# Slot tiles 3 to 12 turned by a transposing DMA of 16-bit halves, the words split and joined on GpSimd

**Profiler page.** One profiled execution on the slowest core, in us unless ns is written; L12 is line 12 of the kernel. 1 busy time (PEld: TensorE's weight loads), 2 busy tenths in 40 slices (PEclk: granted clock), 3 DMA queues, 4 the chain that ended last, 5 costly groups with the idle time before them and its releaser, 6 DMA issues.

```text
span 418.5 us, 8085 instructions
## 1 busy us (share of the span) xinstructions
PE 406.0 (97%) x2781; PEld 326.9 (78%) x2782; DVE 256.4 (61%) x430; ACT 194.8 (47%) x432; POOL 72.0 (17%) x115
## 2 busy tenths in 40 slices
PE   6898999999999999999999999999999999999997
PEld 2677777468888888888888878888888888888885
DVE  4898998699827326362128595666686646454352
ACT  1698997623736436553247554444434143213110
POOL 2687851020111100111210033100000000000000
PEclk9999999999999999999999999999999999999999
DMA  8995552434989924437130035300000000000012
GB/s 279 412 381 174 184 190 80 157 130 140 382 282 397 389 89 140 161 104 272 55 96 25 2 88 197 94 2 0 0 2 0 27 26 0 27 25 27 25 57 93
DMA packets 18334, 54.49 MB, mean 130 GB/s; under 512 B 2048, under 2 KB 2432, under 8 KB 18048
## 3 DMA queue, kind: packets, MB, share of 16 engines
q1 hardware_dynamic: 14432, 44.13, 29.2%
q0 software_dynamic: 2000, 6.56, 5.4%
q10 hardware_dynamic: 1872, 3.41, 2.1%
HBM read 40.46 MB, written 13.63 MB: 129 GB/s over the span
## 4 chain that ended last, share of the span: by engine, by line
PE 83%; DVE 6%; DMA 3%; ACT 3%; issue 2%; POOL 0%; SPq 0%; DVEq 0%; ACTq 0%; POOLq 0%
PE ps L1593 15%; PE ps L1595 15%; PE ps L1594 15%; PE ps L1738 8%; PE ps L1740 8%; PE ps L1739 8%; PE ps L1676 2%; PE ps L1617 2%; PE ps L1452 2%; DMA xin<-xd,slot_list 2%; PE ps L1433 2%; PE ps L1423 2%; DMA kfull<-k_full 2%; PE ps L1588 1%; ACT p L714 1%
## 5 line engine op out<-in xcount | busy, mean ns | idle before, releaser
L1738 PE MATMUL ps<-z_h,mix_h 128*128 128x512 f32 x144 | 56.9, 395 | 0.0
L1740 PE MATMUL ps<-z_h,mix_l 128*128 128x512 f32 x144 | 56.2, 390 | 0.0
L1739 PE MATMUL ps<-z_l,mix_h 128*128 128x512 f32 x144 | 56.2, 390 | 0.0
L1593 PE MATMUL ps<-w_h,hT_h 128*128 128x512 f32 x104 | 42.1, 405 | 0.2 <-DVE w_l L1081 0.2
L714 ACT ACTIVATE p<-s,nmax 128x120 f32<-128x120 f32 x96 | 36.5, 384 | 11.7 <-DVE nmax L948 11.7
L1081 DVE TENSOR_TENSOR w_l<-w_raw,w_h (+1 forms) x32 | 37.5, 1218 | 6.8 <-ACT w_h L765 6.8
L1595 PE MATMUL ps<-w_l,hT_h 128*128 128x512 f32 x104 | 40.7, 392 | 0.0
L1594 PE MATMUL ps<-w_h,hT_l 128*128 128x512 f32 x104 | 40.6, 390 | 0.0
L1593 PE MATMUL ps<-w_h,xT_h 128*128 128x512 f32 x96 | 38.6, 402 | 0.0
L1594 PE MATMUL ps<-w_h,xT_l 128*128 128x512 f32 x96 | 37.5, 391 | 0.0
L1595 PE MATMUL ps<-w_l,xT_h 128*128 128x512 f32 x96 | 37.5, 390 | 0.0
(11 more groups left out here) (266 smaller groups left out, 845.6 us busy)
## 6 DMA issues: line engine op xcount, KB each, us to landing
w_raw<-w SPq DMA_DIRECT2D x32, 512.0 KB, 6.2
mix_raw<-mix SPq DMA_DIRECT2D x6, 768.0 KB, 6.0
kfull<-k_full SPq DMA_DIRECT2D x8, 400.0 KB, 6.4
q_all<-q_t SPq DMA_DIRECT2D x6, 512.0 KB, 7.2
vpad<-v_pad SPq DMA_DIRECT2D x4, 768.0 KB, 8.7
xd<-x_sb SPq DMA_DIRECT2D x12, 256.0 KB, 2.9
ys<-y_sb ACTq DMA_DIRECT2D x12, 256.0 KB, 2.0
out<-o SPq DMA_DIRECT2D x11, 256.0 KB, 2.0
```

The source lines that it names most:

```text
L1593: pe.matmul(ps[:, bank, :], a_h[:, k, :], w_h[:, n, :], start=(k == 0), stop=False)
L1738: pe.matmul(ps[:, i, :], w_h, zh, start=(jb == 0 and m == 0), stop=False)
L1739: pe.matmul(ps[:, i, :], w_h, zl, start=False, stop=False)
L1740: mm = pe.matmul(ps[:, i, :], w_l, zh, start=False, stop=(jb == TPB - 1 and m == 1))
```

**Old kernel.**

- median, lowest, highest of the runs: 420.23, 420.18, 505.96 us
- span of the profiled execution (its time is not given apart from the span): 418.5 us
- PE busy: 406.0 us (97%)
- DVE, ACT, POOL busy: 256.4, 194.8, 72.0 us (61%, 47%, 17%)
- chain that ended last: PE 83%, DVE 6%, DMA 3%, ACT 3%, issue 2%
- slot tiles 3 to 12 turned in: about 97 to 217 us of the span

**Task.**

```python
a = attention(q, k, v)                       # local window 16 plus block summaries, B=2, H=8, S=768, D=64
x = a.transpose(0, 2, 1, 3).reshape(B, S, H * D)
# mixture of experts, one expert e of 8 for each token:
h = np.maximum(x[b, s] @ w1[e], 0.0)         # 512 -> 1024
out[b, s] = p[e] * (h @ w2[e])               # 1024 -> 512
# mixing stage on that output:
theta = x @ w_theta
yr = einsum('ts,bsd->btd', w_tok_r, x * cos(theta)); yi = einsum('ts,bsd->btd', w_tok_i, x * sin(theta))
u = x + yr + yi
return u + np.maximum(u @ w_ch, 0.0)
```

**Modification.** For tiles 3 to 12, GpSimd copies the gathered rows into `halves`, all low 16-bit halves first and then all high ones; a transposing DMA issued by ScalarE turns them into `xinT`, which lies where `xin` lay; GpSimd joins the halves again into `xT_raw`. That tile has the memory of `xT_l`, so the join waits until the first product of the tile before has been computed. `xT_h` and `xT_l` are then taken from `xT_raw` in SBUF in place of PSUM. The gather of a tile waits for the join of the one before. ScalarE and VectorE take the two units of a round ahead of the rounding of x.

```diff
+        xinT = nc.alloc_sbuf_tensor_at("xinT", [P, 2 * KD, P], u16, offset=at[0])
         xin = sb("xin", [P, DM])
         xT_h = sb("xT_h", [P, KD, P], f32r)
+        xT_raw = nc.alloc_sbuf_tensor_at("xT_raw", [P, KD, P], f32, offset=at[0])
         xT_l = sb("xT_l", [P, KD, P], f32r)
...
         x2_1 = nc.alloc_sbuf_tensor_at("x2_1", [P, DM], f32, offset=at[0])
+        halves = nc.alloc_sbuf_tensor_at("halves", [P, 2, DM], u16, offset=at[0])
...
+            def join_slots(t):
+
+                pool.wait_ge(xin_in, t * 16 + 16)
...
+                pool.tensor_copy(halves[:, :, :], xin[:, :].bitcast(u16).rearrange("p (c h) -> p h c", h=2)).then_inc(halves_set, 1)
+                pool.wait_ge(halves_in, t * 16 - 16 * (FIRST_TURNED - 1))
+                pool.wait_ge(m1_done, t + 1)
...
+                pool.tensor_copy(xT_raw[:, :, :].rearrange("p k n -> p (k n)").bitcast(u16).rearrange("p (k n h) -> p h k n", k=KD, h=2),
+                                 xinT[:, :, :].rearrange("p (h k) n -> p h k n", h=2)).then_inc(xTf_ready, 1)
+
+            join_slots(FIRST_TURNED)
...
-            with pool.Fori(4, n3 + 3) as t:
+            with pool.Fori(FIRST_TURNED + 1, n3 + 3) as t:
                 pool.wait_ge(xTf_ready, t)
                 pool.sem_inc(passed_pool, 1)
                 load_slots(t)
+                join_slots(t)
...
+            def turn_slots(t):
+                act.wait_ge(halves_set, t - FIRST_TURNED + 1)
...
+                act.dma_start_transpose(out=xinT[:, :, :], in_=halves[:, :, :].rearrange("p h c -> p (h c)")).then_inc(halves_in, 16)
+
+            def xT_round(t):
+                act.wait_ge(xTf_ready, t + 1)
+                act.activation(xT_h[:, :, :], xT_raw[:, :, :], ACT.Copy).then_inc(xTf_h, 1)
...
             def slot_tile(t, units=False):
                 hT_copy(t)
+                turn_slots(t + 2)
                 split(t, w2_raw, w2_h, w2_in, w2_hi)
                 relu(t + 1)
-                xT_copy(t + 2)
-                split(t + 2, w1_raw, w1_h, w1_in, w1_hi)
                 if units:
                     for i in range(PER):
                         unit(t * PER + i)
+                xT_round(t + 2)
+                split(t + 2, w1_raw, w1_h, w1_in, w1_hi)
                 y_copy(t)
...
+            def xT_rest(t):
+                dve.wait_ge(xTf_h, t + 1)
+                dve.tensor_tensor(xT_l[:, :, :], xT_raw[:, :, :], xT_h[:, :, :].bitcast(f32), ALU.subtract).then_inc(xTf_taken, 1)
...
             product1(2, pe.value_load(table[0:1, N_TILES, N_THIRD:N_THIRD + 1], min_val=0, max_val=1))
-            transpose_slots(3)
             product2(1, 0)
...
             def slot_tile(t):
                 transpose_h(t)
                 product1(t + 1, place_of(t + 1))
-                transpose_slots(t + 2)
                 product2(t, place_of(t))
```

More of the change, by code:

```diff
@@ L37 @@
 NS_MIN = B * S // P
+FIRST_TURNED = 3
 PER = 2
@@ L106, in program @@
     f32, f32r, i32, u32 = mybir.dt.float32, mybir.dt.float32r, mybir.dt.int32, mybir.dt.uint32
-    bf16, fp16 = mybir.dt.bfloat16, mybir.dt.float16
+    bf16, fp16, u16 = mybir.dt.bfloat16, mybir.dt.float16, mybir.dt.uint16
     ACT, ALU, AX = mybir.ActivationFunctionType, mybir.AluOpType, mybir.AxisListType.X
@@ L354, in program @@
         xTf_ready, xTf_taken = sem("xTf_ready"), sem("xTf_taken")
+        halves_set, halves_in = sem("halves_set"), sem("halves_in")
         m1_done, m2_done = sem("m1_done"), sem("m2_done")
@@ L664, in _ @@
             load_slots(2)
-            pool.wait_ge(xTf_ready, 3)
-            load_slots(3)
+            pool.wait_ge(xTf_ready, FIRST_TURNED)
+            load_slots(FIRST_TURNED)
+            def join_slots(t):
+                pool.wait_ge(xin_in, t * 16 + 16)
+                if not isinstance(t, int):
+                    pool.sem_inc(passed_pool, 1)
+                pool.tensor_copy(halves[:, :, :], xin[:, :].bitcast(u16).rearrange("p (c h) -> p h c", h=2)).then_inc(halves_set, 1)
+                pool.wait_ge(halves_in, t * 16 - 16 * (FIRST_TURNED - 1))
+                pool.wait_ge(m1_done, t + 1)
+                if not isinstance(t, int):
+                    pool.sem_inc(passed_pool, 1)
+                pool.tensor_copy(xT_raw[:, :, :].rearrange("p k n -> p (k n)").bitcast(u16).rearrange("p (k n h) -> p h k n", k=KD, h=2),
+                                 xinT[:, :, :].rearrange("p (h k) n -> p h k n", h=2)).then_inc(xTf_ready, 1)
+            join_slots(FIRST_TURNED)
             pool.wait_ge(table_ready, 1)
@@ L769, in xT_copy @@
                 act.activation(xT_h[:, :, :], ps[:, B_XTF, :].rearrange("p (a k) -> p a k", k=P), ACT.Copy).then_inc(xTf_h, 1)
+            def turn_slots(t):
+                act.wait_ge(halves_set, t - FIRST_TURNED + 1)
+                if not isinstance(t, int):
+                    act.sem_inc(passed_act, 1)
+                act.dma_start_transpose(out=xinT[:, :, :], in_=halves[:, :, :].rearrange("p h c -> p (h c)")).then_inc(halves_in, 16)
+            def xT_round(t):
+                act.wait_ge(xTf_ready, t + 1)
+                act.activation(xT_h[:, :, :], xT_raw[:, :, :], ACT.Copy).then_inc(xTf_h, 1)
             def relu(t, bank=B_H):
@@ L819, in _ @@
                 unit(n)
+            turn_slots(3)
             relu(2)
-            xT_copy(3)
             for n in range(PER, 2 * PER):
                 unit(n)
+            xT_round(3)
             split(3, w1_raw, w1_h, w1_in, w1_hi)
@@ L1129, in xT_copy, with hT_copy @@
                                   xT_h[:, :, :].bitcast(f32), ALU.subtract).then_inc(xTf_taken, 1)
-            def hT_copy(t, halves=range(2)):
-                for c in halves:
+            def xT_rest(t):
+                dve.wait_ge(xTf_h, t + 1)
+                dve.tensor_tensor(xT_l[:, :, :], xT_raw[:, :, :], xT_h[:, :, :].bitcast(f32), ALU.subtract).then_inc(xTf_taken, 1)
+            def hT_copy(t, parts=range(2)):
+                for c in parts:
                     dve.wait_ge(hT_hi, t * 2 + (c + 1))
@@ L1265, in slot_tile @@
                 split(t, w2_raw, w2_h, w2_l, w2_hi, w2_split)
-                xT_copy(t + 2)
-                split(t + 2, w1_raw, w1_h, w1_l, w1_hi, w1_split)
                 if units:
@@ L1270, in slot_tile @@
                         unit(t * PER + i)
+                xT_rest(t + 2)
+                split(t + 2, w1_raw, w1_h, w1_l, w1_hi, w1_split)
             def turned(n):
@@ L1321, in _ @@
                 unit(n)
-            xT_copy(3)
             for n in range(PER, 2 * PER):
                 unit(n)
+            xT_rest(3)
             split(3, w1_raw, w1_h, w1_l, w1_hi, w1_split)
```

**Predicted.** TensorE was taken to bound the stretch changed: 420.2 us, less 5.8 us of transposes, plus 5.6 us, mainly about 5 us for slower transfers in busy DMA slices, gave 420 us, range 414 to 450.

**Outcome.** The kernel now needs 7.3% more time.

With the change the kernel takes 450.35 us (median of 4 runs, 449.38 to 451.87), against 420.21 us before in the same session: ratio 1.0725, 95% interval [1.0706, 1.0744], so 30 us slower.

A forecast was written before the change was run, and what follows sets the result against it.

The forecast's parts named there:

- within 2%: Whole kernel: time stays within 2% of the 420.2 us before, chance 0.52; slower by over 2% 0.45, faster 0.03.
- TensorE loses 0.58 us of transposes in each round: TensorE, ten tiles: four slot transposes of 0.58 us a round go, 5.8 us less, 414.4 us if nothing else binds.
- The loop takes 6.8 us plus the DMA, so the DMA may take 4.9 us: Join to join, through one buffer set: 6.8 us + T must fit an 11.7 us round; just fits or misses by 1 us.
- The transposing DMA takes 4 to 6 us: Turn of the halves: T estimated from a plain 256 KB store landing in 3.0 us, half as much again or double.
- The rounds with busy DMA engines lose some 1.5 us each, about 5 us: Slices from 105 to 146 us: both loop transfers slow down, 1.5 us on each of three or four tiles, eating the gain.
- The sum's 5.6 us: Amount added back in the forecast's sum: 420.2 - 5.8 + 5.6 = 420 us.
- ScalarE issues the DMA ahead of the w2 split, a small delay: ScalarE, tiles with a new expert: the DMA issue stands ahead of the w2 split; a small delay, given no number.
- If the DMA takes 8 us or more, nine rounds at 3.1 us more give 442 us: Strongest way to the other side: loop of 14.8 us sets the round, about 442 us; slower by over 2% had 0.45.

**Why the prediction was wrong.**

The forecast was 420 us, range 414 to 450, with 0.52 on "within 2%"; the kernel takes 450.35 us. The main cause of the outcome: the change puts two transfers in series (the gather and the transposing DMA) and ScalarE's fixed order behind them between TensorE and its operands, and bulk loads share the DMA engines in just the rounds concerned. A transposing DMA that lands in 2.8 us alone took 14.0 us beside them. With the expert loads cut to an eighth and the zero fill moved away, the cost of the change fell from 30.1 us to 10.75 us (435.99 against 425.24 us for the old kernel with the same cut), so 19.4 us of it is shown to hang on these loads. How much is the weights' and how much the zeros' was not measured.

- "TensorE loses 0.58 us of transposes in each round": right in kind, 0.5 us in size. Undisturbed rounds went from 12.27 to 11.77 us, ten rounds give 5 us.
- "The loop takes 6.8 us plus the DMA, so the DMA may take 4.9 us": the join was sized at 1.04 us from a plain GpSimd copy and takes 1.34 us (the median of ten); the split fits. Undisturbed rounds take 11.8 us, and three of the ten joins wait for TensorE and not for a DMA, so the loop does fit, as forecast.
- "The transposing DMA takes 4 to 6 us": it takes 2.8 us alone, less than assumed, and up to 14.0 us beside bulk loads. One number for both situations, with 1.5 us on top for the busy ones, was the mistake.
- "The rounds with busy DMA engines lose some 1.5 us each, about 5 us": this term is the step that failed. Two rounds lost 13.6 and 16.3 us, later ones 4.5 and 1.0 us, 35.4 us in all. The sum's 5.6 us doesn't say how it is made up beyond this term. The forecast scaled the transfer a little for sharing; the trace shows two things in the 14 us of tile 4's DMA, issued at 126.17. First it hardly moves: from 126 to 131 us only 32 packets under 512 B pass, while ScalarE's own store of y, issued 0.7 us ahead of it in the same queue, takes 8.5 us to land (the plain stores' median is 2.6 us):

```profile
DMA packets 309, 1.54 MB, mean 308 GB/s; under 512 B 32, under 2 KB 32, under 8 KB 309
...
ys<-y_sb ACTq DMA_DIRECT2D x1, 256.0 KB, 8.5
```

Then its short packets pass beside the long ones of the other queue. From 131 to 139 us:

```profile
DMA packets 2319, 2.96 MB, mean 370 GB/s; under 512 B 1083, under 2 KB 1083, under 8 KB 2318
...
q1 hardware_dynamic: 1179, 2.51, 84.8%
q10 hardware_dynamic: 1139, 0.44, 20.3%
```

The 1,083 packets under 512 B stand beside 1,179 of q1, nearly one to one, though q1 carries 2.51 MB. The undisturbed DMA of tile 7, 179 to 183 us, has the same 1,056 short packets:

```profile
DMA packets 1056, 0.26 MB, mean 66 GB/s; under 512 B 1056, under 2 KB 1056, under 8 KB 1056
...
q10 hardware_dynamic: 1056, 0.26, 29.1%
```

They are through in about 1.1 us there, against about 7.5 us in the stretch above. What the store ahead in the queue costs was not run alone. The Trainium skill, page "DMA: Bandwidth & Descriptors", section "Queues, rings and completion order", says that each DMA engine takes turns between the queues it has work for, a whole packet at a time, and counts some 9 to 17 descriptors to a packet. Turns in equal numbers fit this trace; how many of the profile's packets go in one turn it doesn't show. The Trainium skill, page "Advanced Engine Details and Errata", section "DMA Advanced Topics", states that transposing DMAs are as fast as regular ones: the trace agrees for the usual landing (median 2.8 us, the plain copy's 3.1 us), and not beside bulk loads, where the plain copy's worst was 8.8 us and the transposing one's 14.0 us.

With the plain copy in its place the kernel took 440.7 us, so what is special to the transposing DMA costs 9.6 us, and any transfer in that place pays the rest. By rounds, 7.5 us of the difference lie in the one that waits for tile 3, whose DMA met a stall and not turns (see the last section), and 3.4 us in the next; no other round differs by more than 1.1 us.

- "ScalarE issues the DMA ahead of the w2 split, a small delay": under-sized. On ScalarE, after the change:

```profile
144.67 1.09 ACT L810 ACTIVATE hT_h<-ps 128x512 fp32r<-128x512 f32 x2 [1.03 <-issue]
150.98 1.30 ACTq L796 DMA_TRANSPOSE xinT<-halves  x1
154.01 3.90 ACT L786 ACTIVATE w_h<-w_raw 128x1024 fp32r<-128x1024 f32 x4 [8.26 <-issue]
```

Tile 5's halves were late because of its gather, and the w2 split, which had only the copy of h ahead of it (done at 145.8), ran at 154.01. TensorE waited for it:

```profile
156.55 0.79 PE L1630 MATMUL ps<-w_h,hT_h 128*128 128x512 f32 x1 [5.84 <-DVE w_l L1114]
```

It waited 2.66 us again for the split that began at 206.20. With the expert loads cut to an eighth and the zero fill moved, letting ScalarE split w2 ahead of the issue brought 4.8 us (435.99 to 431.23 us). With the full loads the same reordering made things worse, 460.0 us: the next 2 MB of weights start when a gather lands, and ScalarE, no longer held up, issues that tile's DMA 1.1 us behind them. Tried on tiles 6 to 12 alone, such a DMA landed in 13.1 us, against 7.6 us when it was issued 4.9 us behind the load.

- Left out of the forecast: TensorE's clock. It idled 11.87 us before the first line here and then ran at the lower level:

```profile
123.61 0.80 PE L1630 MATMUL ps<-w_h,xT_h 128*128 128x512 f32 x1 [11.87 <-DVE w_l L1114]
124.20 0.63 PE L1631 MATMUL ps<-w_h,xT_l 128*128 128x512 f32 x1
124.63 0.63 PE L1632 MATMUL ps<-w_l,xT_h 128*128 128x512 f32 x1
```

Matmuls start every 0.43 us at the half clock (1.2 GHz), where the kernel before has one every 0.23 us at full clock. PEclk was 1.00 throughout before, and 0.76 to 0.86 in six stretches of 12 us after; so a hole costs more than its width. The 11.87 us are tile 3's: its DMA landed at 118.5, and behind the join and the rounding of x ScalarE began the w1 split of a new expert only at 121.08.

- "If the DMA takes 8 us or more, nine rounds at 3.1 us more give 442 us": the side was right, the pattern wrong. It isn't nine rounds by a little but four rounds, two of them by a lot.

Bounded and not settled: why 6.0 us over the old kernel with the same cut stay when the loads are cut and w2 is split first. Its round 2 is 4.5 us too long, and TensorE's wait in it is on the trace:

```profile
119.72 0.50 PE L1631 MATMUL ps<-w_h,xT_h 128*128 128x512 f32 x1 [2.59 <-DVE w_l L1115]
```

Tile 3's halves were ready at 106.4 there, but ScalarE came to the DMA at 109.84, behind two units and 3.1 us of idle time ahead of them; it was joined at 114.58, x was rounded at 115.95, and only then came the w1 split (117.19). Matmuls behind the wait start every 0.43 us for some 3 us. So ScalarE's order counts here a second time, for w1 and not w2. No run puts the w1 split ahead of the rounding, and the moving of the two units ahead of it was not run alone.

**What to carry to other kernels.**

A transfer put on a critical loop is to be priced at the worst traffic it will meet, not by its median: look at what stands ahead of it in its own queue, and count its packets against those of the queue that it shares the engines with (here 1,083 short ones beside 1,179 long ones took 7.5 us, and 1.1 us alone). Work moved off a bound engine brought 0.5 us a round and exposed each round to 14 us, so look first at what else moves in those rounds. On an engine that runs in order, a wait for a far-off transfer must not stand ahead of work that the bound engine needs; but moving it also moves the transfer, here to just behind a load that waits for the same gather.

**What the runs showed of the hardware.**

- Issuing a transposing DMA holds ScalarE's order for about the length of its row, 1.28 to 1.45 us, against 0.5 us for a plain DMA. With w2 split first the relu into `h_sb` began 1.42 us after the issue did (149.32 to 150.74). Where the w2 split follows, the split began 3.0 us after (150.98 to 154.01, 137.05 to 140.03), and 2.4 us after a plain DMA (139.33 to 141.75); there the program reads the expert from the table and branches in between, so the rest lies in these steps.
- The first transposing DMA, tile 3's, met something else than sharing by turns. The slices of 104 to 119 us (0.375 us each), in tenths and GB/s:

```profile
DMA  8999999979799998900099999944079112268987
GB/s 284 371 426 393 426 350 295 208 175 240 295 417 354 277 193 148 72 1 9 9 97 53 49 72 85 89 36 34 23 57 144 30 34 35 51 154 328 492 328 328
```

From about 110 to 117 us the engines read as busy, mostly at 9, while they moved under 100 GB/s for most of it. The 67 packets of the weights' queue held the engines for 58.0% of their time and the 392 of ScalarE's for 58.6% in these 7 us, so 0.97 and 0.17 us each on average; in the kernel before, 639 packets of the weights' queue took 0.15 us each (99.6% of 105 to 111 us), and the 1,056 transposing packets of tile 7 took 0.018 us each (29.1% of 179 to 183 us). It came when expert weights and transposing packets were under way together, and not at tile 4, beside the zeros. With the plain DMA in its place tile 3's transfer landed in 6.4 us, at 363 GB/s over 103 to 112 us, so the stall hangs on the transposing DMA. Why it comes is open.
- GpSimd copies 128 rows of 1,024 16-bit elements in 1.03 us in most of the splits (strided source; up to 2.04 us) and in 1.34 us with a strided destination (the join), against 1.04 us for 24 rows of 1,024 float32 elements in the kernel before.
